# Reordering VectorE and ScalarE work in the early slots of a fused attention and two-MLP kernel

### Which function is being tuned?

```python
# q, k, v: (4, 8, 576, 64)
scores = scale * q @ k.T + bias            # ALiBi slopes, causal, window 128
attn = exp(scores - max); attn /= sum
x = attn @ v                               # -> (2304, 512)
h = x @ w_in                               # (512, 2048)
P = a[0] + a[1]*h + a[2]*h**2 + a[3]*h**3
Q = 1 + |b[0]|*|h| + |b[1]|*h**2
y = (P / (Q + 1e-6)) @ w_out               # (2048, 512)
h = y @ w2_in                              # (512, 2048)
g = where(h > 0, h, exp(min(h, 0)) - 1)
out = g @ w2_out                           # (2048, 512)
```

### What was edited?

Five orders are changed; no operation is added or removed. In slot 7 (FS - 1) ScalarE splits x before the exponent and VectorE does its low part right after the scores' bias. In slot 13 the scale factors of the first tile of y (`factors_y(0)`) and its high part (`high_y(0)`) move from the end of slot 12 into the middle of slot 13. From slot 14 on VectorE does the polynomial before the weight pieces, and ScalarE evacuates the up projection before the exponent in odd slots too. The second half of SPLIT_AT moves most pieces a slot sooner, the last one to slot 19, and three pieces change places in ORDER.

```diff
-ORDER += [(2, 0), (3, 0), (3, 1), (3, 2), (3, 3), (3, 7), (2, 1), (3, 4), (2, 2), (3, 5), (2, 3), (3, 6)]
+ORDER += [(2, 0), (3, 0), (3, 1), (3, 2), (3, 3), (3, 7), (2, 1), (2, 2), (3, 4), (3, 5), (3, 6), (2, 3)]
 ORDER += [(2, n) for n in range(4, 8)]
 SPLIT_AT = (-3, -2, -2, -1, 0, 0) + (1, 1, 1, 2, 2) + (3, 3, 4, 5, 5)
-SPLIT_AT += (9, 9, 10, 11, 11, 12, 13, 14, 14, 15, 16, 16) + (17, 18, 19, 20)
+SPLIT_AT += (8, 9, 9, 10, 11, 11, 12, 12, 13, 14, 15, 16) + (16, 17, 18, 19)
@@ ScalarE, slots 0 to 13
                     if s >= 1:
                         high1(s - 1)
+                    if s == Y_HIGH + 1:
+                        high_y(0)
+                    if s == FS - 1:
+                        split_x()
                     exponent()
-                    split_x()
+                    if s != FS - 1:
+                        split_x()
@@ ScalarE, from slot 14
                         high1(s - 1)
-                    if u % 2 and u < UNITS:
-                        exponent()
                     if s < STEPS:
                         evac1(s)
-                    if u % 2 == 0 and u < UNITS:
+                    if u < UNITS:
                         exponent()
...
-                if (s - Y_HIGH) % FS == 0 and 0 <= (s - Y_HIGH) // FS < TILES:
+                if (s - Y_HIGH) % FS == 0 and 1 <= (s - Y_HIGH) // FS < TILES:
                     high_y((s - Y_HIGH) // FS)
@@ VectorE, slots 0 to 13
                     bias_scores()
+                    if s == FS - 1:
+                        low_x()
                     if s >= 0:
                         next_queries()
+                        if s == Y_FACTORS + 1:
+                            factors_y(0)
                         denominator(s)
...
                         reciprocals()
-                        low_x()
+                        if s != FS - 1:
+                            low_x()
@@ VectorE, from slot 14
                         denominator(s)
+                        polynomial(s)
                         for w, n in pieces:
                             piece_low(w, n)
-                        polynomial(s)
...
-                if (s - Y_FACTORS) % FS == 0 and 0 <= (s - Y_FACTORS) // FS < TILES - 1:
+                if (s - Y_FACTORS) % FS == 0 and 1 <= (s - Y_FACTORS) // FS < TILES - 1:
                     factors_y((s - Y_FACTORS) // FS)
```

### What does the profiler show before the change?

How to read it: one execution, slowest core, us unless ns; L and a number is a source line. 1 busy time by engine, 2 the same in 40 slices (tenths; PEclk the granted TensorE clock), 3 DMA queues, 4 the chain that set the end, 5 groups by cost and what they waited for, 6 DMA issues and landing times.

```text
span 934.0 us, 19468 instructions
## 1 busy us (share of the span) xinstructions
PE 889.9 (95%) x7420; PEld 679.9 (73%) x7420; DVE 678.1 (73%) x1453; ACT 578.7 (62%) x1127; POOL 101.4 (11%) x114
## 2 busy tenths in 40 slices
PE   6689988899989999999999999999999999999997
PEld 4477776677767777777777777777777777777664
DVE  5689879989787778777867787778777866664332
ACT  3698778876566666666666666656565655553342
POOL 1512221101010001010101010101010000000000
PEclk9799999999999999999999999999999999999999
DMA  9992431143423222322232223232313100000001
GB/s 263 289 275 88 119 100 34 42 125 102 103 60 103 57 63 66 91 57 66 63 92 57 72 58 91 57 72 60 91 52 83 47 24 1 4 12 12 1 24 23
DMA packets 159917, 72.39 MB, mean 78 GB/s; under 512 B 93840, under 2 KB 149712, under 8 KB 159824
## 3 DMA queue, kind: packets, MB, share of 16 engines
q1 hardware_dynamic: 159536, 71.14, 28.7%
q10 hardware_dynamic: 288, 0.00, 0.0%
HBM read 53.48 MB, written 17.57 MB: 76 GB/s over the span
## 4 chain that ended last, share of the span: by engine, by line
PE 69%; DVE 17%; issue 5%; ACT 3%; DMA 3%; POOL 1%; SPq 1%; ACTq 0%; DVEq 0%; POOLq 0%
PE psum L819 16%; PE psum L821 15%; PE psum L820 15%; PE psum L917 6%; PE psum L919 6%; PE psum L918 5%; DVE w_lo L1337 4%; DVE temps L1388 2%; PE psum L796 2%; DVE temps L1381 2%; PE psum L747 2%; DVE temps L1400 1%; DMA temps<-moe_w_in 1%; DVE temps L1397 1%; ACT temps L1072 1%
## 5 line engine op out<-in xcount | busy, mean ns | idle before, releaser
L819 PE MATMUL psum<-x_hi,w_hi 128*128 128x256 f16 x576 | 158.1, 274 | 5.6 <-DVE x_lo L1306 2.7
L819 PE MATMUL psum<-g,w_hi 128*128 128x256 f16 x576 | 158.3, 275 | 3.9 <-issue 2.6
L819 PE MATMUL psum<-late,w_hi 128*128 128x256 f16 x576 | 157.0, 273 | 2.2 <-issue 1.4
L821 PE MATMUL psum<-g,w_lo 128*128 128x256 f16 x576 | 158.4, 275 | 0.0
L820 PE MATMUL psum<-g,w_hi 128*128 128x256 f16 x576 | 158.4, 275 | 0.0
L820 PE MATMUL psum<-x_lo,w_hi 128*128 128x256 f16 x576 | 157.6, 274 | 0.0
L821 PE MATMUL psum<-x_hi,w_lo 128*128 128x256 f16 x576 | 157.4, 273 | 0.0
L820 PE MATMUL psum<-late,w_hi 128*128 128x256 f16 x576 | 157.0, 273 | 0.0
L821 PE MATMUL psum<-late,w_lo 128*128 128x256 f16 x576 | 157.0, 273 | 0.0
L1381 DVE SCALAR_TENSOR_TENSOR temps<-temps,small 128x512 f32<-128x512 f32 x72 | 57.5, 799 | 89.8 <-ACT temps L1072 89.8
L917 PE MATMUL psum<-w_hi,late 128*128 128x512 f16 x288 | 109.3, 379 | 4.3 <-DVE late L1418 2.2
(11 more groups left out here) (153 smaller groups left out, 1810.3 us busy)
## 6 DMA issues: line engine op xcount, KB each, us to landing
prob_rows<-prob SPq DMA_DIRECT2D x49, 256.0 KB, 2.0
late<-moe_w_in SPq DMA_DIRECT2D x13, 512.0 KB, 6.6
temps<-prob_rows SPq DMA_DIRECT2D x100, 64.0 KB
probT<-prob_rows SPq DMA_DIRECT2D x96, 64.0 KB
v_in<-v SPq DMA_DIRECT2D x19, 256.0 KB, 4.7
out<-final SPq DMA_DIRECT2D x16, 256.0 KB, 2.1
late<-moe_w_out SPq DMA_DIRECT2D x7, 512.0 KB, 3.8
w_hi<-moe_w_out SPq DMA_DIRECT2D x6, 512.0 KB, 6.5
```

The lines of the kernel that those rows point to most:

```text
L819: pe.matmul(out_ap, ws[0], ms[0], start=first, stop=False, skip_group_check=True)
L821: return pe.matmul(out_ap, ws[1], ms[0], start=False, stop=last, skip_group_check=True)
```

### How fast was the old version?

| | |
|---|---|
| time, median of 3 runs | 936.94 us (936.45 to 937.03) |
| profiled execution, its own time | 935.82 us |
| its span, first to last instruction | 934.0 us |
| PE busy | 889.9 us, 95% |
| PEld busy | 679.9 us, 73% |
| DVE busy | 678.1 us, 73% |
| ACT busy | 578.7 us, 62% |
| POOL busy | 101.4 us, 11% |
| chain that ended last | PE 69%, DVE 17%, issue 5%, ACT 3%, DMA 3% |
| mean granted TensorE clock | 0.989 |

### What was expected?

TensorE sets the pace in slots 7 to 20, stopped at times by VectorE and ScalarE. Savings 2.5 + 1.9 + 2.7 = 7.1 us, plus 1, minus 2.6, about 5.5 us, gave 931.5 us, range 927.5 to 936.5.

### Faster or slower?

New time over old: 0.993, so faster.

The changed kernel takes 930.31 us, median of 6 runs (929.97 to 930.48); the kernel before, run beside it, 936.75 us (936.06 to 938.0). The ratio is 0.993, 95% interval 0.9917 to 0.9943: 6.4 us faster, near the 931.5 us that was forecast and inside the range.

What follows compares the result with a forecast made beforehand.

Steps and rivals of the forecast that it cites:

- Slot 7: In slot 7, splitting attention output before exponent and denominator should remove the up projection's first-tile wait for x_lo, 2.5 us.
- Slot 13: In slot 13 the query copy no longer stands behind y's scale factors, removing most of the 1.9 us wait for qT.
- The polynomial: From slot 14 on, polynomial before weight piece and, in odd slots, evacuation before exponent should remove two waits, together 2.7 us.
- The moved pieces: Two more pieces in slots 8 to 13, where VectorE is nearly full, cost up to 2.6 us, some hidden in slot 8.
- The other side: Later-starting low pieces leave reloads less time; they stop ScalarE more than once, about 940 us; slower by over 0.2%: 0.11.
- short stops: Stops of TensorE behind the named waits, expected to go too, perhaps 1 us.

### Why was the prediction right, and where its sum was not?

The kernel went from 936.75 to 930.31 us, where 931.5 was forecast. The main cause of the 6.4 us: from the first matmul of the second MLP (slot 14) to slot 23 TensorE, which sets the pace there, stood idle for 4.66 us before and is never idle now; this stretch went from 107.49 to 103.00 us. The stretch from slot 6 up to it, which ends when VectorE has made the low part of y, went from 74.63 to 73.41 us. The sum, 4.5 + 1.2 = 5.7 us, is the difference of the spans of the traced executions within 0.1 us (934.0 - 928.4 = 5.6 us).

This comes of two halves that partly work against each other. With the new orders inside the slots alone the kernel takes 927.86 us. With the weight pieces moved a slot sooner alone it takes 934.63. In the first stretch the orders alone win 4.8 us (69.87 us) and the moved pieces take back 3.5 of them (73.41 us). In the second the orders alone win 2.9 us (104.60 us) and the pieces alone 4.1 (103.38 us), for each takes off much of the same stops. The clock blurs these last two figures: at the start of the second stretch it is at its lower level, 1.2 GHz, in the changed kernel (0.57 from 180 to 184 us) and with the orders alone, and not before the change or with the pieces alone. With slot 7 put back as it was, the clock is at its higher level there and TensorE as fully busy, and the stretch takes 101.67 us. By that, the lower level cost the changed kernel 103.00 - 101.67 = 1.3 us.

Point by point:

- Slot 7: the forecast was that TensorE's wait of 2.5 us for the low part of x goes. It goes, and with the orders alone the kernel is 2.5 us ahead from slot 8 to slot 12. In the changed kernel the lead is gone at slot 9.
- Slot 13: the forecast was most of the 1.9 us that TensorE waited for the copy of the queries (qT). With the orders alone that wait falls to 0.2 us, and TensorE's lead grows from 2.56 us at slot 12 to 4.71 at the second MLP's first matmul, by 2.15. The size was near, the path another: VectorE no longer waits 1.19 us for ScalarE, which evacuates the up projection ahead of the scaling of y, and a `tensor_tensor` of the polynomial takes 0.68 us there instead of 1.65. In the changed kernel the wait for qT still takes 1.4 us, as a second extra piece (1.28 us) stands on VectorE ahead of it in slot 12.
- The polynomial: the forecast gave 2.7 us (waits of 0.88 and 1.83 us) to its place ahead of the weight piece. The waits go, but in the changed kernel its place is not what takes them off: with the pieces put ahead of it again the kernel takes 930.48 us and TensorE has no stop of note from 183 to 275 us. Either half takes them off. The first was behind two weight pieces in slot 14, where there is now one. The second, at 261 us, had two causes: the reload of the last piece landed 9.5 us after its issue, so that ScalarE stood 4.8 us and all that follows in that slot came late, and then a weight piece of 1.28 us stood ahead of the polynomial. With the reload in slot 18 (3.3 us to landing, no wait) it is gone; with the orders alone it is gone too, though ScalarE stands 5.5 us for the reload. The profile names the instruction that came last and not what made it late.
- The moved pieces: the forecast was a cost of at most 2 x 1.29 = 2.6 us in slots 8 to 13, some of it hidden in slot 8. It is 3.5 us with the new orders (73.41 - 69.87). The size was low because slot 8 hid nothing: TensorE waits at its end for the maximum of the weight norms, which comes 130.30 - 127.95 = 2.35 us later with the extra piece. 1.2 us of that is the piece, and 0.96 the polynomial's first half, which took 1.65 us instead of 0.69 because its start now fell into an operation of GpSimd. The other extra piece, in slot 12, costs the remaining 1.2 us.
- The other side (reloads that stop ScalarE more than once, 940 us) did not come. In the changed kernel the reloads stop ScalarE for 2.0 us in all from 180 us on, in time that it had. Such a stop can be brought about: with slots 8 to 12 left as they were and one extra piece in slot 13, the reload behind it was late and ScalarE stood 3.6 us, but VectorE was then 1.9 us late for the second MLP already, from the extra work; that kernel took 928.98 us.

So the time was right in part because errors offset each other: 3.7 us forecast for slots 14 to 20 (2.7, and 1 of short stops behind them) against 4.5 measured, by another way than was forecast; 1.8 us forecast for slots 7 to 13 (2.5 + 1.9 - 2.6) against 1.2. Where the clock falls was in no term of the sum, and in these traces it moves 1.3 us. What stays open is how much the evacuation ahead of the exponent is worth by itself: put back, the kernel took 930.81 us in the median, 0.5 more, inside the scatter, but in its traced execution of 934.45 us TensorE stood 2.16 us behind the second MLP's start. That the best of both halves can be had together was tried only with that one other placing, 928.98 us.

### What carries over to other kernels?

Take a change of two halves apart even when it is faster: here the new orders without the moved pieces took 927.86 us, 2.5 less than the whole change. Work that is brought forward is paid for in the slots that receive it, so look there for a wait at the end of the slot (here a maximum that all of TensorE's next slot stands behind) and not only at the mean busy share. And follow a wait back past the instruction that the profile names: a polynomial that came late was in part a transfer that came late (9.5 us from issue to landing), and one cure was where the transfer was issued. Compare the granted clock of two stretches before you explain their difference: here its place alone made 1.3 us.

### What did the runs show of the hardware?

The same `tensor_tensor` of VectorE (two float32 operands in SBUF, 128 x 512) takes 0.69 us in most slots and 1.65 us where it starts while GpSimd runs its own subtraction. The changed kernel, slot 8, GpSimd and VectorE:

```profile
124.68 1.74 POOL L654 TENSOR_TENSOR g<-temps,g 128x512 f16<-128x512 f32 x1 [2.71 <-ACT g L1088]
125.31 1.65 DVE L1391 TENSOR_TENSOR temps<-temps 128x512 f32<-128x512 f32 x1
```

And the kernel with the new orders alone, where VectorE started first:

```profile
123.58 1.67 POOL L654 TENSOR_TENSOR g<-temps,g 128x512 f16<-128x512 f32 x1 [1.68 <-ACT g L1088]
123.53 0.69 DVE L1391 TENSOR_TENSOR temps<-temps 128x512 f32<-128x512 f32 x1
```

In the second VectorE keeps its 0.69 us. The Trainium skill, page "SBUF — State Buffer", section "Who interferes with whom", says that a VectorE instruction with two SBUF inputs contends with a GpSimd instruction that reads SBUF, and that the order of issue decides which of the two is held up. These two traces agree: 1.65 us for VectorE where it came second, 0.69 where it came first. A reordering by a microsecond thus changes the price of instructions that it doesn't touch.

TensorE's clock did not fall at the same places in two builds. After stops of 2.56 and 2.47 us at the same point, the first matmul of the second MLP, the granted clock was 0.52 from 181 to 184 us in the changed kernel and 1.00 with slot 7 put back. At the lower level (1.2 GHz) the first 13 matmuls started 0.21 us apart, at the higher 0.11.

A load of 512 KB took 3.3 to 3.5 us to land when it was issued in slot 18, and 9.5 and 8.9 us in slot 19 (before, and with the orders alone), where the row of maxima of y is read back for all partitions and 256 KB of v are loaded behind it on the same queue. That these are what slows it was not tried.
